# Expert tiles of 112 token slots in place of 128, in a kernel of attention, routed experts and a feed-forward layer

### Which function is being tuned?

```python
def _moe_ref(x, w_skip, w_gate, w1, w2):      # x 3072x384, w1 8x384x1024, w2 8x1024x384
    do_compute = x @ w_skip > 0
    out = x.copy()
    xc = x[do_compute]
    logits = xc @ w_gate
    e_idx = np.argmax(logits, axis=1)
    ...  # gate_w: the softmax value of the chosen expert
    for e in range(E):
        mask = e_idx == e
        h = np.maximum(xc[mask] @ w1[e], 0.0)
        y[mask] = gate_w[mask, None] * (h @ w2[e])
    out[do_compute] = xc + y
    return out

def _moe2_ref(x, w_in, w_out):                # 384 -> 2048 -> 384
    h = x @ w_in
    return (h * np.tanh(softplus(h))) @ w_out
```

### Which lines change?

Tiles have 112 slots and pairs 224. The number of tile columns is 2 * (ceil(3072 / 224) + 8) = 44, where it was 40. The counts, places and offsets of the routing are in these units; all tiles and banks of the expert stage are cut to 112 partitions or 224 columns.

```diff
--- before.py
+++ after.py
@@ -753,8 +753,9 @@
 KF2 = F2 // P
 ZERO_ROW, SINK_ROW = B * S, B * S + 1
 ROWS = B * S + 2
-PAIR = 2 * P
-MAX_TILES = 2 * (NT // 2 + E_N)
+TILE = 112
+PAIR = 2 * TILE
+MAX_TILES = 2 * (-(-B * S // PAIR) + E_N)
 TL = MAX_TILES + 4
 PARTS = 4
 NE1 = E_N + 1
@@ -1019,7 +1020,7 @@
     wr = sb("wr", [P, KD, CG])
     xT = sb("xT_r", [P, KD, GR, JT * P])
     lgT = sb("lgT", [P, JT * P])
-    slots_T = sb("slots_T", [GR * CG, P])[:]
+    slots_T = sb("slots_T", [GR * CG, TILE])[:]
     lg = sb("lg", [P, NT, NE1])
     top = sb("top", [P, NT, 1])
     work = sb("work", [P, 3, NT * E_N])
@@ -1030,7 +1031,7 @@
     iota_e = sb("iota_e", [P, NT, E_N], I32)
     iota_ef = sb("iota_ef", [P, NT, E_N])
     iota_c = sb("iota_c", [P, NE1, NT], I32)
-    iota_s = sb("iota_s", [P, 1, P], I32)
+    iota_s = sb("iota_s", [P, 1, TILE], I32)
     iota_l = sb("iota_l", [P, 1, MAX_TILES], I32)
     number = sb("number", [P, NT], I32)
     number_f = sb("number_f", [P, NT, 1])
@@ -1048,7 +1049,7 @@
     first = sb("first", [P, E_N + 1])
     off = sb("off", [P, NE1, 1])
 
-    in_slot = x_sb[:, :, 0:P]
+    in_slot = x_sb[:, :, 0:TILE]
     in_tile = x_sb[:, :, P:P + 2 * MAX_TILES]
     hot_tile = x_sb[:, :, 2 * P:2 * P + MAX_TILES]
     empty = sb("empty", [P, 2, MAX_TILES])
@@ -1087,7 +1088,7 @@
             pool.memset(zeros[:], 0.0).then_inc(zero_ok, 1)
             pool.iota(iota_e[:], pattern=[[0, NT], [1, E_N]], base=0, channel_multiplier=0).then_inc(iotas, 1)
             pool.iota(iota_c[:], pattern=[[1, NE1], [0, NT]], base=0, channel_multiplier=0).then_inc(iotas, 1)
-            pool.iota(iota_s[:], pattern=[[0, 1], [1, P]], base=0, channel_multiplier=0).then_inc(iotas, 1)
+            pool.iota(iota_s[:], pattern=[[0, 1], [1, TILE]], base=0, channel_multiplier=0).then_inc(iotas, 1)
             pool.iota(iota_l[:], pattern=[[0, 1], [1, MAX_TILES]], base=0, channel_multiplier=0).then_inc(iotas, 1)
             pool.iota(number[:], pattern=[[P, NT]], base=1, channel_multiplier=1).then_inc(iotas, 1)
 
@@ -1101,8 +1102,8 @@
             pool.wait_ge(padded, 16)
             pool.wait_ge(first_ids, 1)
             for h in range(2):
-                pool.indirect_dma_start(out=loads.xg[:, h], out_offset=None, in_=x_all,
-                                        in_offset=bass.IndirectOffsetOnAxis(ap=tile_ids[0][:, h:h + 1], axis=0))\
+                pool.indirect_dma_start(out=loads.xg[0:TILE, h], out_offset=None, in_=x_all,
+                                        in_offset=bass.IndirectOffsetOnAxis(ap=tile_ids[0][0:TILE, h:h + 1], axis=0))\
                     .then_inc(loads.xg_in, 16)
 
         @block.scalar
@@ -1172,11 +1173,11 @@
                 if j % (NT // SLOT_PARTS) == 0:
                     pe.wait_ge(slot_ok, j // (NT // SLOT_PARTS) + 1)
                 for r in range(2):
-                    mm = pe.matmul(ps[r * P // 2:r * P // 2 + MAX_TILES, 7, 0:P], in_tile[:, j, r * MAX_TILES:(r + 1) * MAX_TILES],
+                    mm = pe.matmul(ps[r * P // 2:r * P // 2 + MAX_TILES, 7, 0:TILE], in_tile[:, j, r * MAX_TILES:(r + 1) * MAX_TILES],
                                    in_slot[:, j], start=(j == 0), stop=(j == NT - 1))
             mm.then_inc(by_slot, 1)
             pe.wait_ge(slots_copied, 2)
-            pe.transpose(ps[:, 6, 0:P], slots_T, ident[:]).then_inc(by_tile, 1)
+            pe.transpose(ps[0:TILE, 6, 0:P], slots_T, ident[:]).then_inc(by_tile, 1)
 
         @block.vector
         def _(dve):
@@ -1205,7 +1206,7 @@
                .then_inc(diff_ok, 1)
             dve.memset(allone[:], 1.0)
             dve.tensor_copy(number_f[:, :, 0], number[:])
-            dve.memset(off[:, E_N], float(2 * TL * P))
+            dve.memset(off[:, E_N], float(2 * TL * TILE))
             link(dve.tensor_copy(iota_ef[:], iota_e[:]))
 
             link(dve.tensor_scalar(do[:], lg[:, :, E_N], 0.0, None, ALU.is_gt))
@@ -1231,7 +1232,7 @@
 
             link(dve.tensor_copy(base[:, :, 0], cum[:].rearrange("p (e t) -> p e t", e=NE1)[:, :, 0]))
             link(dve.tensor_tensor(ntile[:], base[:, 1:NE1, 0], base[:, 0:E_N, 0], ALU.subtract))
-            link(dve.tensor_scalar(ntile[:], ntile[:], 1.0 / PAIR, (P - 0.5) / PAIR, ALU.mult, ALU.add))
+            link(dve.tensor_scalar(ntile[:], ntile[:], 1.0 / PAIR, (TILE - 0.5) / PAIR, ALU.mult, ALU.add))
             link(dve.tensor_scalar(ntile[:], ntile[:], MAGIC, MAGIC, ALU.add, ALU.subtract))
             link(dve.tensor_scalar(ntile[:], ntile[:], 1.0, None, ALU.max))
             dve.memset(first[:, 0:1], 0.0)
@@ -1244,9 +1245,9 @@
             dve.wait_ge(hot_ok, 1)
             link(dve.tensor_tensor(pos[:], pos[:], hot[:], ALU.mult))
             link(dve.tensor_reduce(slot[:, :, 0], pos[:].rearrange("p e t -> p t e"), AX.X, ALU.add))
-            link(dve.tensor_scalar(slot_tile[:], slot[:], 1.0 / P, -(P / 2 - 0.5) / P, ALU.mult, ALU.add))
+            link(dve.tensor_scalar(slot_tile[:], slot[:], 1.0 / TILE, -(TILE / 2 - 0.5) / TILE, ALU.mult, ALU.add))
             link(dve.tensor_scalar(slot_tile[:], slot_tile[:], MAGIC, MAGIC, ALU.add, ALU.subtract))
-            dve.scalar_tensor_tensor(slot[:], slot_tile[:], -float(P), slot[:], ALU.mult, ALU.add).then_inc(placed, 1)
+            dve.scalar_tensor_tensor(slot[:], slot_tile[:], -float(TILE), slot[:], ALU.mult, ALU.add).then_inc(placed, 1)
             dve.wait_ge(placed, 1)
             dve.wait_ge(x_saved, B * 16)
             by_tiles = [P, NT, MAX_TILES]
@@ -1256,7 +1257,7 @@
                    .then_inc(in_tile_ok, 1)
             for m in range(SLOT_PARTS):
                 part = slice(m * NT // SLOT_PARTS, (m + 1) * NT // SLOT_PARTS)
-                shape = [P, NT // SLOT_PARTS, P]
+                shape = [P, NT // SLOT_PARTS, TILE]
                 dve.tensor_tensor(in_slot[:, part], iota_s[:].broadcast_to(shape), slot[:, part].broadcast_to(shape),
                                   ALU.is_equal).then_inc(slot_ok, 1)
 
@@ -1264,15 +1265,15 @@
             dve.wait_ge(ids_padded, 2)
             for r in range(2):
                 part = slice(r * P // 2, r * P // 2 + MAX_TILES)
-                dve.tensor_copy(slots_T[part], ps[part, 7, 0:P]).then_inc(slots_copied, 1)
+                dve.tensor_copy(slots_T[part], ps[part, 7, 0:TILE]).then_inc(slots_copied, 1)
             dve.wait_ge(by_tile, 1)
-            numbers = ps[:, 6, 0:MAX_TILES]
+            numbers = ps[0:TILE, 6, 0:MAX_TILES]
             for r, row in enumerate((ZERO_ROW, SINK_ROW)):
-                link(dve.tensor_scalar(empty[:, r], numbers, 0.0, float(row + 1), ALU.is_equal, ALU.mult))
-                op = dve.scalar_tensor_tensor(tile_ids[r][:, 0:MAX_TILES], numbers, 1.0, empty[:, r], ALU.subtract, ALU.add)
+                link(dve.tensor_scalar(empty[0:TILE, r], numbers, 0.0, float(row + 1), ALU.is_equal, ALU.mult))
+                op = dve.scalar_tensor_tensor(tile_ids[r][0:TILE, 0:MAX_TILES], numbers, 1.0, empty[0:TILE, r], ALU.subtract, ALU.add)
                 if r == 0:
                     op.then_inc(first_ids, 1)
-            dve.tensor_copy(tile_gates[:, 0:MAX_TILES], ps[:, 6, P // 2:P // 2 + MAX_TILES])
+            dve.tensor_copy(tile_gates[0:TILE, 0:MAX_TILES], ps[0:TILE, 6, P // 2:P // 2 + MAX_TILES])
             low_part(dve, 0, loads.raw1, loads.hi1, loads.lo1, loads.w1_hi, loads.w1_ok)
 
 
@@ -1307,13 +1308,13 @@
         return ctx.enter_context(nc.semaphore(name))
 
     BANKS = KF1 // 2
-    xg, xg_in = loads.xg, loads.xg_in
-    xn = sb("xn", [P, 2, DM])
-    xk = sb("xk", [P, 2, DM])
-    yk = sb("yk", [P, 2, DM])
-    gate = sb("gate", [P, 2])
-    id_read = sb("id_read", [P, 2], I32)
-    id_write = sb("id_write", [P, 2], I32)
+    xg, xg_in = loads.xg[0:TILE], loads.xg_in
+    xn = sb("xn", [TILE, 2, DM])
+    xk = sb("xk", [TILE, 2, DM])
+    yk = sb("yk", [TILE, 2, DM])
+    gate = sb("gate", [TILE, 2])
+    id_read = sb("id_read", [TILE, 2], I32)
+    id_write = sb("id_write", [TILE, 2], I32)
     x_hi = sb("xe_hi", [P, KD, PAIR], F32R)
     x_lo = sb("xe_lo", [P, KD, PAIR], F32R)
     hid_hi = sb("hid_hi", [P, KF1, PAIR], F32R)
@@ -1321,9 +1322,9 @@
     w1_hi, w1_lo = (w.rearrange("p (k f) -> p k f", k=KD) for w in (loads.hi1, loads.lo1))
     w2_hi, w2_lo = (w.rearrange("p (k f) -> p k f", k=KF1) for w in (loads.hi2, loads.lo2))
     ps = ctx.enter_context(nc.psum_tensor("ps_moe", [P, 8, 512], F32))
-    psH = [ps[:, b].rearrange("p (f t) -> p f t", f=2) for b in range(BANKS)]
-    psT = ps[:, 4:6].rearrange("p b n -> p (b n)")[:, 0:KD * PAIR].rearrange("p (k t) -> p k t", k=KD)
-    psY = [ps[:, 6 + h, 0:DM] for h in range(2)]
+    psH = [ps[:, b, 0:2 * PAIR].rearrange("p (f t) -> p f t", f=2) for b in range(BANKS)]
+    psT = ps[:, 4:6].rearrange("p b n -> p (b n)")[:, 0:KD * 2 * P].rearrange("p (k t) -> p k t", k=KD)[:, :, 0:PAIR]
+    psY = [ps[0:TILE, 6 + h, 0:DM] for h in range(2)]
```

(12 more changed lines are left out.)

### What did one profiled run look like?

One profiled execution on the slowest core, in us unless ns is written; L12 is line 12 of the kernel. 1 busy time (PEld: TensorE's weight loads), 2 busy tenths in 40 slices (PEclk: granted clock), 3 DMA queues, 4 the chain that ended last, 5 costly groups with the idle time before them and its releaser, 6 DMA issues. The chain is left out here.

```text
span 925.6 us, 15173 instructions
## 1 busy us (share of the span) xinstructions
PE 845.9 (91%) x5835; PEld 786.2 (85%) x5835; DVE 598.4 (65%) x865; ACT 527.6 (57%) x810; POOL 156.2 (17%) x166
## 2 busy tenths in 40 slices
PE   6487999999997749999995999999999999999998
PEld 5255877778786549999995899999999999999998
DVE  4658989989772756886871666655555555555553
ACT  6557777877553404555541566565565555555554
POOL 3224325434340012323231000000000000000000
PEclk9678999999998879999997999999999999999999
DMA  4320352232312325667632120000100000000000
GB/s 163 128 78 26 104 180 79 80 101 79 112 54 98 134 82 193 255 224 262 246 108 86 52 77 27 26 27 1 35 18 27 27 26 26 26 27 1 26 1 26
DMA packets 27238, 77.36 MB, mean 84 GB/s; under 512 B 3624, under 2 KB 16224, under 8 KB 25120
## 3 DMA queue, kind: packets, MB, share of 16 engines
q1 hardware_dynamic: 24864, 69.33, 21.7%
q0 software_dynamic: 2304, 7.08, 2.2%
HBM read 63.71 MB, written 12.59 MB: 82 GB/s over the span
## 5 line engine op out<-in xcount | busy, mean ns | idle before, releaser
L1645 DVE SCALAR_TENSOR_TENSOR tb<-tb,ps_ffn 128x384 f32<-128x384 f32 x128 | 65.2, 550 | 112.0 <-ACT tb L1594 112.0
L1673 PE MATMUL ps_ffn<-x_hi,w_ffn_hi 128*128 128x384 f32 x384 | 131.4, 342 | 4.4 <-DVE tb L1645 3.0
L1673 PE MATMUL ps_ffn<-w_ffn_hi,g_hi 128*128 128x384 f32 x384 | 132.0, 344 | 0.8 <-DVE g_lo L1653 0.8
L1675 PE MATMUL ps_ffn<-x_hi,w_ffn_lo 128*128 128x384 f32 x384 | 130.1, 339 | 0.0
L1674 PE MATMUL ps_ffn<-x_lo,w_ffn_hi 128*128 128x384 f32 x384 | 130.1, 339 | 0.0
L1675 PE MATMUL ps_ffn<-w_ffn_hi,g_lo 128*128 128x384 f32 x384 | 129.6, 338 | 0.0
L1674 PE MATMUL ps_ffn<-w_ffn_lo,g_hi 128*128 128x384 f32 x384 | 129.6, 337 | 0.0
L1590 ACT ACTIVATE tb<-tb 128x768 f32<-128x768 f32 x64 | 54.2, 846 | 90.7 <-DVE tb L1639 90.7
L1653 DVE TENSOR_TENSOR g_lo<-tb,g_hi 128x768 fp32r<-128x768 f32 x64 | 61.3, 958 | 58.4 <-ACT g_hi L1601 58.4
L1601 ACT ACTIVATE g_hi<-tb 128x768 fp32r<-128x768 f32 x64 | 54.2, 846 | 69.4 <-DVE tb L1645 69.4
L1673 PEld LDWEIGHTS ps_ffn<-x_hi,w_ffn_hi 128*128 128x128 f32 x384 | 72.5, 189 | 7.7 <-DVE tb L1645 5.4
(11 more groups left out here) (216 smaller groups left out, 1856.1 us busy)
## 6 DMA issues: line engine op xcount, KB each, us to landing
w_raw<-w_in SPq DMA_DIRECT2D x16, 1536.0 KB, 6.3
qk<-qk_in SPq DMA_DIRECT2D x24, 384.0 KB, 3.2
v<-v_in SPq DMA_DIRECT2D x24, 192.0 KB, 3.2
x_all<-x_sb SPq DMA_DIRECT2D x4, 1152.0 KB, 4.8
xg<-x_all SPq DMA_DIRECT2D x24, 192.0 KB, 2.7
out<-ob SPq DMA_DIRECT2D x24, 192.0 KB, 1.9
re<-a_re_in SPq DMA_DIRECT2D x7, 576.0 KB, 3.7
im<-a_im_in SPq DMA_DIRECT2D x7, 576.0 KB, 3.9
```

Source lines behind the costliest of these rows:

```text
L1645: dve.scalar_tensor_tensor(t[:, f], t[:, f], 1.0, psH[j % 2][:, f], ALU.subtract, ALU.mult)\
L1673: pe.matmul(out_ap, l_hi, r_hi, start=start, stop=False)
L1675: return pe.matmul(out_ap, l_lo, r_hi, start=False, stop=stop)
```

### How fast was the old version?

| | before |
|---|---|
| median of 3 runs | 925.97 us (925.82 to 930.42) |
| profiled execution: time, span | 927.3 us, 925.6 us |
| PE busy | 845.9 us (91%) |
| DVE busy | 598.4 us (65%) |
| ACT busy | 527.6 us (57%) |
| POOL busy | 156.2 us (17%) |
| mean granted clock of TensorE | 0.959 |

### What happened to the run time?

Change in run time: -0.37%.

| | before | after |
|---|---|---|
| median, 20 runs each on the same chip | 929.36 us (922.99 to 930.42) | 924.58 us (921.93 to 927.71) |
| ratio after / before | | 0.9963, 95% interval 0.9948 to 0.9977 |
| profiled execution: time, span | 927.3, 925.6 us | 924.97, 923.2 us |
| PE busy | 845.9 us | 839.4 us |
| POOL busy | 156.2 us | 159.6 us |

The ratio means 3.4 us less (0.0037 x 928); the two medians lie 4.8 us apart, within what the interval of the ratio allows (2.1 to 4.8 us), and the text goes by the ratio.

What follows compares the result with a forecast made beforehand. TensorE was taken to bound the expert stage, at 8.6 us, 0.6 us and 8.3 us, about 17.5 us a pair. Savings of 5.8 us in the first product and some 0.3 us at the edges led to 920 us, range 916 to 942.

Steps and rivals of the forecast that it cites:

- One pair for each expert, before and after: Expert stage: 192 records of a first-product line, 24 a pair, are 8 pairs, one per expert; matmuls per pair stay unchanged.
- the way to slower that the prediction gave (936 us): Expert stage: an expert with 225 to 256 tokens needs two pairs; a ninth pair of about 16.5 us gives 936 us.
- First product 0.120 us to 0.110 us a matmul, 5.8 us for 576 of them: First product on TensorE: with 224 moving columns, matmuls start every 0.110 us, not 0.120 us, saving 5.8 us.
- The floor: First product: loading 128 weight columns may limit spacing, as two loads start 0.11 us apart; at 0.120 us nothing is saved.
- the 7.6 us that the prediction drew from two spacings: First product: at 0.41 ns a column, 224 columns start every 0.107 us; 0.013 us x 576 matmuls saves 7.6 us.
- Second product and its 112 stationary columns: no change: Second product on TensorE: it still moves 384 columns, so its narrower weights (112) are hidden.
- The rival at 1060 us: Narrow f32r matmuls run like plain f32, 3.3 times the time, each 0.35 us; kernel 1060 us, chance 13%.
- 0.3 us for evictions and turns at the edges, routing well under 1 us: Expert stage's edges: shorter evictions and turns save some 0.3 us; routing changes by well under 1 us.
- VectorE (13 of 17 us in a pair) and ScalarE have room: Expert stage: VectorE, busy 13 of 17 us, and ScalarE have room; no cost given for GpSimd or first gathers.

### Why was the prediction wrong: the saving on TensorE came, and much of it was given back through GpSimd?

The main cause of the small gain: the narrower first product saved 4.7 us on TensorE, near what was forecast, but at the start of the expert stage GpSimd's reads of the indices were now blocked for the length of a row of VectorE's subtractions, and TensorE stood still 4.0 us longer for the first two gathers of tokens. The experiment that shows it makes VectorE wait in the changed kernel until GpSimd has read: GpSimd's first issue falls from 3.72 to 1.17 us and its first copy from 4.24 to 0.18 us, and the kernel's ratio to before is 0.9931 (0.9909 to 0.9952) in place of 0.9963 (0.9948 to 0.9977), 6.4 us saved in place of 3.4 us. The two intervals just touch; in the profiled executions the stretch from the indices to the feed-forward stage is 3.4 us shorter.

What sets the blocking off, as far as the runs show, is the narrowing of VectorE's own instructions ahead of its rows. With only VectorE's copies cut to 112 partitions, and nothing changed in pairs or products, the kernel before has the same long GpSimd instructions and is slower by 3.8 us (1.0041, 1.0024 to 1.0058). The way back was shown in part: with two of these copies at 128 partitions again in the changed kernel, GpSimd's copies of the indices were short, but its first issue stayed long and the ratio stayed at 0.9966.

Point by point:

- *One pair for each expert, before and after.* Right. A line of the first product has 192 records in both, 24 a pair, which is 8 pairs; no expert spilled into a second pair, which was the way to slower that the prediction gave (936 us).
- *First product 0.120 us to 0.110 us a matmul, 5.8 us for 576 of them.* Nearly right. It is 0.1115 us, which would be 4.9 us for 576; but the sum took every matmul at the full clock, and the first 19 to 24 of the stage ran at the lower clock (granted 0.50 to 0.52), 0.213 us apart before and after, so 4.7 us were saved. The floor was read from two loads that start 0.11 us apart, and it is the load: in a kernel with another shape for each expert the spacing was 0.1115, 0.1114 and 0.1108 us for 224, 192 and 128 moving columns as long as 128 columns were stationary, and 0.1035 us at 224 moving columns with 112 stationary. Without that floor, by an estimate from the 0.1035 us, 224 columns would have saved 9.5 us (0.0165 x 576), more than the 7.6 us that the prediction drew from two spacings: the line through them gave 0.107 us, and 0.1035 us was measured. Between 112 and 128 stationary columns the load grows by 0.0132 us, 0.83 ns a column. The Trainium skill, "TensorE: Matmul & The Clock Gate", section "LDWEIGHTS (loading the stationary operand)", gives columns / 1.2 ns, which is 0.83 ns a column and 107 ns for 128; the trace agrees in the slope and lies 5 ns above in the value.
- *Second product and its 112 stationary columns: no change.* Right: a pair fell from 17.63 to 17.02 us, all of it in the first product's 72 x 0.0085 us.
- *The rival at 1060 us: narrow f32r matmuls at the rate of plain f32.* It did not occur: even 128 moving columns started every 0.111 us.
- *0.3 us for evictions and turns at the edges, routing well under 1 us.* Of the right size: the first turn and the work beside it are 0.2 us shorter, and routing is 0.5 us shorter up to the write of the indices.
- *VectorE (13 of 17 us in a pair) and ScalarE have room; GpSimd and the wait for the first gathers are put at nothing.* This is the step that failed. It went by busy shares in the middle of the stage, and left out its start, and GpSimd, which reads the indices and issues the gathers beside VectorE's rows. The first gather's issue went from 1.19 to 3.72 us and the first copy of indices from 0.76 to 4.24 us. TensorE paid 1.87 us more from the indices to its first turn, and 2.12 us waiting for the second gather. In the later pairs a gather has most of a 17 us pair to land in, and no wait follows.

The profiled executions fit: from the indices to the feed-forward stage 163.3 us before, 162.0 us in the changed kernel, 158.6 us with VectorE waiting, 166.4 us for the kernel before with copies of 112 partitions.

What the rows show about the blocking: beside a row, each of GpSimd's first two copies of the indices ends 0.04 to 0.05 us behind the end of a VectorE instruction, of the first of the row (128-partition copy ahead) or of the last (112-partition copy ahead). The Trainium skill, "SBUF — State Buffer", section "Who interferes with whom", says that a VectorE instruction with two SBUF inputs contends with a GpSimd instruction that reads SBUF, and calls the port pair that they share an exclusive lock. The traces agree that they contend; they add that GpSimd may be kept out for four or five such instructions in a row, 3.25 and 4.24 us.

What stays open: why a copy of 112 partitions ahead of the row decides this. For VectorE's copy of the gathered tokens (xn) both directions were run and both changed the outcome (4.24 to 0.76 us when widened, 0.76 to 4.23 us when narrowed). For the first gather's issue only narrowing did: VectorE's copy of the gates (tile_gates) at 112 partitions took it from 1.19 to 3.72 us in the kernel before, but at 128 partitions in the changed kernel it stayed at 4.03 us. There the two instructions ahead of that copy, which write the indices, are at 112 partitions too (and 44 columns for 40), which was not tried apart. The moment at which GpSimd comes does not explain it: with only GpSimd's reads narrowed in the kernel before, the issue started 0.59 us into the row and took 1.41 us; with the copies widened in the changed kernel it started 0.56 us into it and took 4.03 us. Open too is the 1.6 us between the saving by ratio and by the traces: the stretch and routing give 1.8 us, the ratio 3.4 us, its interval reaching down to 2.1 us.

### What carries over to other kernels?

When a matmul's moving side is cut, look at the load of its stationary side first: the spacing of matmuls was the larger of the two here, and two loads that start with nothing between them (0.11 us apart in the kernel before) showed that floor ahead of the change. Look at the granted clock as well: where it was 0.50, 224 columns were no faster than 256. An engine with a small busy share can sit on the way at a stage's start: for each stage ask who makes the first operands ready, what runs beside it, and whether both read SBUF. Cutting partitions took no time off VectorE's copy of xn (0.55 us at 128 and at 112), so such a helper can stay at full width; here that freed the reads behind it, though not the first issue, and holding VectorE back with a wait was what made the kernel faster.

### What did the runs show of the hardware that was not expected?

- A plain VectorE copy of 112 partitions in place of 128, ahead of a row of two-input subtractions, makes a GpSimd copy of 2 columns wait for the whole row: 4.24 against 0.76 us, and 3.25 against 0.65 us.
- GpSimd's own partitions (112 or 128) make no difference to that: 4.24 us in both with the narrow VectorE copy, 0.76 us in both with the wide one.
- At the full clock f32r matmuls with 128 stationary columns start 0.1108 to 0.1115 us apart, whether 128, 192 or 224 columns move. With 112 it is 0.0982 us at 192 moving columns and 0.1035 us at 224, where the moving side takes over, and 0.0603 us for 64 x 128 (stationary x moving).
- At a granted clock of 0.50 they started 0.213 us apart with 128 stationary columns, at 224 moving columns as at 256.
